# A load order over two DMA queues, other hands for the key copies, and V's block sums put in place by a DMA

### Which function is being tuned?

```python
k_sum = k.reshape(B, H, nb, block, D).max(axis=3)
v_sum = v.reshape(B, H, nb, block, D).mean(axis=3)
scores_l = scale * np.matmul(q, k.transpose(0, 1, 3, 2))           # |i - j| < 16 only
scores_s = scale * np.einsum('bhsd,bhnd->bhsn', q, k_sum) + np.log(block)
a = softmax(np.concatenate([scores_l_m, scores_s], axis=-1))
x = np.matmul(a, np.concatenate([v, v_sum], axis=2))               # attention
h = x @ w_in
x = (h * (1.0 / (1.0 + np.exp(-1.702 * h)))) @ w_out               # feed-forward
out[token] = gate * (np.maximum(x @ w1[e], 0.0) @ w2[e])           # its expert e
```

### Which lines change?

- The second stretch of keys is loaded from ScalarE's queue, at the start of the program; SyncE loads the first stretch, the first queries, the third stretch, and then V, ahead of the other queries. The late keys, weights 1 to 3, the late queries and the gate's weights are issued later than before.
- Of the four PSUM-to-`kT` copies of an early key stretch ScalarE makes three and VectorE one (before: two and two); VectorE takes the block maxima of a stretch after the copy of the next.
- The block sums of V are copied once per batch from PSUM to `vsum`, and one DMA per batch spreads them into all four `vwin` buffers. Before, ScalarE made four copies per batch.
- The late keys' transposes use PSUM banks 4, 6, 6, 7, 6, 7 (before: 4, 6, 6, 6, 6, 6) and wait for other evacuations.
- At the end of the first batch's loop, the weight splits, the context of group 7 and its `xhi` and `xlo` stand earlier in their engines' programs; beside the feed-forward steps ScalarE's `turned_weights` stands before `g_hi`. The second batch's block sums are formed one step later (slot 6).

```diff
 (SyncE)
             load_keys(0)
-            load_keys(1)
             load_q(0)
             load_keys(2)
-            load_q(1)
             for n in range(ST // 2):
                 load_values(n)
-            load_q(2)
+            load_q(1)
...
+            load_q(2)
             load_q(3)
+            def load_sums(b):
+                sp.wait_ge(vs_sb, b + 1)
+                sp.dma_start(vwin[LOC:KEYS, :, :], vsum[LOC:KEYS, :].unsqueeze(1).broadcast_to([NSUM, RING, DM])
+                             ).then_inc(sums_in, 16)
+            load_sums(0)
             for i in range(FAST):
-                if i % 2 == 0:
-                    load_q(i // 2 + RING)
                 if RING <= i:
                     load_window(i)
-                if i in (2, 4, 6):
-                    load_keys(ST // 2 + i // 2 - 1)
-                if i in (3, 5, 7, 9):
-                    load_weights((i - 3) // 2)
+                if i in (0, 2):
+                    load_q(i // 2 + RING)
+                if i in (4, 8):
+                    load_weights(i // 4 - 1)
+                if i in (7, 9, 11):
+                    load_keys(ST // 2 + (i - 7) // 2)
+            load_weights(2)
+            load_q(ST)
+            load_weights(3)
             for n in range(ST // 2, ST):
                 load_values(n)
+            for p in range(ST + 1, ST + RING):
+                load_q(p)
 (ScalarE)
+            act.dma_start(kst[:, 1, :, :], kv_src[0][0, 1]).then_inc(k_in[1], 16)
...
-                for e in range(2):
-                    dst, src = turned_keys(n, 0, e, KEY_BANKS[n], range(PAIRS))
+                for r, e in ((0, 0), (0, 1), (1, 0)):
+                    dst, src = turned_keys(n, r, e, KEY_BANKS[n], range(PAIRS))
...
             for i in range(FAST):
+                if i == FAST - 3:
+                    split_in(0)
+                if i == FAST - 2:
+                    split_out(0)
                 if i >= 5:
                     context_high(i - 5, 5 + (i - 5) % 2)
+                if i == FAST - 1:
+                    context_high(DEEP - 1, 6)
...
                 exponent(i)
-                if 3 <= i < 3 + RING:
+                if i == 2:
                     act.wait_ge(vs_ps, ST)
-                    act.wait_ge(pads, 1)
-                    act.copy(vwin[LOC:KEYS, i - 3, :], ps[0:NSUM, 7, :]).then_inc(sums_ok, 1)
+                    act.copy(vsum[LOC:KEYS, :], ps[0:NSUM, 7, :]).then_inc(vs_sb, 1)
 (VectorE)
-            for n in range(ST // 2):
-                keys(n)
+            keys(0)
+            keys(1)
+            key_max(0)
+            keys(2)
+            key_max(1)
+            key_max(2)
             for i in range(FAST):
                 score(i, 1, 0)
+                if i == FAST - 1:
+                    context_low(i - 5, 5 + (i - 5) % 2)
+                    maximum(i)
+                    context_low(DEEP - 1, 6)
...
-            context_low(DEEP - 1, 6)
 (TensorE)
             def late_keys(n, half):
                 at = ST // 2 + 2 * (n - ST // 2) + half
+                bank = late_bank(at)
                 pe.wait_ge(k_in[n - ST // 2], 32)
-                if at == ST // 2:
+                if bank == 4:
                     pe.wait_ge(pt_ok, DEEP)
-                else:
-                    pe.wait_ge(kt_sb, 2 * at)
-                    pe.wait_ge(ktv_sb, 2 * at)
+                elif at == ST // 2 + 2:
+                    late_evacuated(2)
+                elif at == ST // 2 + 4:
+                    late_evacuated(3)
+                elif at == ST // 2 + 3:
+                    pe.wait_ge(pt_ok, DEEP + 2)
+                elif at == ST // 2 + 5:
+                    pe.wait_ge(xlo_ok, DEEP + 2)
...
             for i in range(FAST):
...
+                if i == FAST - 1:
+                    pe.wait_ge(xlo_ok, i - 5)
+                    context(i - 4, 5 + (i - 4) % 2)
                 scores(i, 1, 0)
...
                 if n == SUMS_SLOT:
-                    pe.wait_ge(pt_ok, turn_group(n) + 1)
+                    pe.wait_ge(xlo_ok, context_group(n) + 1)
                     for i in range(ST // 2):
                         late_values(i)
```

More of the change, by code:

```diff
@@ L190, in attention_gelu_ffn_routed_experts @@
         wg_landed = sem("wg_landed")
-        pads, sums_ok, va_ok, lg_sb = map(sem, ("pads", "sums_ok", "va_ok", "lg_sb"))
+        pads, sums_in, va_ok, lg_sb = map(sem, ("pads", "sums_in", "va_ok", "lg_sb"))
         kt_ps, kt_sb, ks_done, vs_ps, vs_sb = map(sem, ("kt_ps", "kt_sb", "ks_done", "vs_ps", "vs_sb"))
@@ L271, in attention_gelu_ffn_routed_experts, with by_act_keys, by_dve_keys @@
         LATE_KEYS = {0: 3, 1: 4, 2: 5}
-        SUMS_SLOT = 5
+        SUMS_SLOT = 6
         def late_bank(at):
-            return 4 if at == ST // 2 else 6
+            return (4, 6, 6, 7, 6, 7)[at - ST // 2]
+        def by_act_keys(first):
+            return 3 * ST // 2 if first else 3 * ST // 2 + 2 * ST
+        def by_dve_keys(first):
+            return ST // 2 if first else ST // 2 + 2 * ST
         TURN_SLOTS = {NF + 1 + i: i for i in range(TPC)}
@@ L301, in load_keys @@
                 if n >= ST // 2:
-                    sp.wait_ge(kt_ps, n - ST // 2 + 1)
+                    sp.wait_ge(kt_ps, ST // 2)
                 sp.dma_start(kst[:, n % (ST // 2), :, :], kv_src[0][n // (ST // 2), n % (ST // 2)]
@@ L331, in _ @@
                 load_window(g)
+            load_q(2)
             load_q(3)
+            def load_sums(b):
[3 more added lines that the diff above has]
+            load_sums(0)
             for i in range(FAST):
-                if i % 2 == 0:
-                    load_q(i // 2 + RING)
                 if RING <= i:
                     load_window(i)
-                if i in (2, 4, 6):
-                    load_keys(ST // 2 + i // 2 - 1)
-                if i in (3, 5, 7, 9):
-                    load_weights((i - 3) // 2)
-                if i == 8:
-                    sp.dma_start(wg[:, :, :], w_gate.rearrange("(k p) e -> p k e", p=P)).then_inc(wg_landed, 16)
+                if i in (0, 2):
[7 more added lines that the diff above has]
+            load_weights(3)
             for n in range(ST // 2, ST):
                 load_values(n)
+            for p in range(ST + 1, ST + RING):
+                load_q(p)
+            sp.dma_start(wg[:, :, :], w_gate.rearrange("(k p) e -> p k e", p=P)).then_inc(wg_landed, 16)
             def load_raw1(e, half):
@@ L372, in _ @@
                     load_q(query_pair(n) + RING)
+                if n == SUMS_SLOT:
+                    sp.wait_ge(o_ps, FAST)
+                    load_sums(1)
                 if n in (NF + 1, 2 * NF + 1):
@@ L454, in keys_of @@
                 after(pool, s_ps, g - 1)
-                pool.wait_ge(kt_sb, ST if g < GB else 3 * ST)
-                pool.wait_ge(ktv_sb, ST if g < GB else 3 * ST)
+                pool.wait_ge(kt_sb, by_act_keys(g < GB))
+                pool.wait_ge(ktv_sb, by_dve_keys(g < GB))
                 pool.tensor_copy(kcat[:, u, :, 0:LOC], kT[:, :, g * QG:g * QG + LOC]).then_inc(kc_ok, 1)
@@ L557, in keys @@
                     act.wait_ge(pads, 1)
-                for e in range(2):
-                    dst, src = turned_keys(n, 0, e, KEY_BANKS[n], range(PAIRS))
+                for r, e in ((0, 0), (0, 1), (1, 0)):
+                    dst, src = turned_keys(n, r, e, KEY_BANKS[n], range(PAIRS))
+                    if r == 1:
+                        act.wait_ge(ktv_sb, n + 1)
                     act.copy(dst, src).then_inc(kt_sb, 1)
@@ L614, in _ @@
                     query(i // 2 + 1, 0)
-                if i == FAST - 1:
-                    context_high(DEEP - 1, 6)
                 exponent(i)
-                if 3 <= i < 3 + RING:
+                if i == 2:
                     act.wait_ge(vs_ps, ST)
-                    act.wait_ge(pads, 1)
-                    act.copy(vwin[LOC:KEYS, i - 3, :], ps[0:NSUM, 7, :]).then_inc(sums_ok, 1)
[L623 to L626, removed]
+                    act.copy(vsum[LOC:KEYS, :], ps[0:NSUM, 7, :]).then_inc(vs_sb, 1)
             def step(n):
@@ L634, in step @@
                         act.wait_ge(vs_ps, ST + ST // 2)
+                        act.wait_ge(sums_in, 16)
                         act.copy(vsum[LOC:KEYS, :], ps[0:NSUM, 7, :]).then_inc(vs_sb, 1)
@@ L642, in step @@
                     act.activation(sig[:, u, :], ps[:, u, :], ACT.Sigmoid, scale=1.702).then_inc(sig_ok, 1)
+                if turn_group(n) is not None:
+                    turned_weights(turn_group(n), 7)
                 if c == NC_ - 1 and 1 <= f <= TPC // 2:
@@ L652, in step @@
                     context_high(context_group(n), 7)
-                if turn_group(n) is not None:
-                    turned_weights(turn_group(n), 7)
                 if query_pair(n) is not None:
@@ L660, in step @@
                     late_keys(LATE_KEYS[n], 1)
[L661 to L665, removed]
                 if c == NC_ - 1 and 1 <= f <= TPC // 2:
```

(61 more changed lines are left out.)

### Where does the old version spend its time?

One profiled execution on the slowest core, in us unless ns is written; L12 is line 12 of the kernel. 1 busy time (PEld: TensorE's weight loads), 2 busy tenths in 40 slices (PEclk: granted clock), 3 DMA queues, 4 the chain that ended last, 5 costly groups with the idle time before them and its releaser, 6 DMA issues.

```text
span 596.1 us, 10102 instructions
## 1 busy us (share of the span) xinstructions
PE 551.1 (92%) x3244; PEld 441.4 (74%) x3245; DVE 322.8 (54%) x529; ACT 292.3 (49%) x482; POOL 127.7 (21%) x191
## 2 busy tenths in 40 slices
PE   4976798989998999999999999989999999999984
PEld 3354676778786778788888888867788888888763
DVE  6466865566665664664536667573727122147620
ACT  3486555666665664664444456433535122246420
POOL 4574212222222222210000010002413112123120
PEclk9998999999998997999999999999999999999997
DMA  9989543333434231232431940107915411116200
GB/s 234 222 191 211 142 120 84 85 85 88 116 98 153 82 89 35 76 101 77 143 100 53 354 158 1 70 15 274 362 56 193 165 35 53 35 40 269 85 20 22
DMA packets 88532, 71.41 MB, mean 120 GB/s; under 512 B 34415, under 2 KB 71279, under 8 KB 88496
## 3 DMA queue, kind: packets, MB, share of 16 engines
q1 hardware_dynamic: 85936, 63.34, 36.6%
q0 software_dynamic: 2560, 7.61, 3.6%
HBM read 64.63 MB, written 7.08 MB: 120 GB/s over the span
## 4 chain that ended last, share of the span: by engine, by line
PE 65%; issue 16%; DVE 8%; ACT 6%; POOL 3%; DMA 1%; DVEq 0%; ACTq 0%; POOLq 0%
PE ps L1180 54%; PE ps L1174 5%; PE ps L1357 2%; POOL sc L465 1%; PE ps L1204 1%; ACT ex L584 1%; PE ps L1248 1%; POOL pn L472 1%; PE ps L1228 1%; ACT ex L581 1%; DVE sm L849 1%; DVE w1s L1124 1%; DVE gf L909 1%; DMA kst<-in_k_dram 1%; DVE kT L798 1%
## 5 line engine op out<-in xcount | busy, mean ns | idle before, releaser
L1180 PE MATMUL ps<-xhi,wi_hi 128*128 128x512 f32 x192 | 78.3, 408 | 3.1 <-DVE xlo L825 3.1
L1180 PE MATMUL ps<-wo_hi,g_hi 128*128 128x512 f32 x192 | 78.4, 408 | 0.0
L1180 PE MATMUL ps<-xlo,wi_hi 128*128 128x512 f32 x192 | 76.8, 400 | 0.0
L1180 PE MATMUL ps<-xhi,wi_lo 128*128 128x512 f32 x192 | 76.7, 399 | 0.0
L1180 PE MATMUL ps<-w1s,xs_hi 128*128 (+1 forms) x240 | 75.6, 396 | 1.0 <-DVE xs_lo L1017 1.0
L1180 PE MATMUL ps<-wo_hi,g_lo 128*128 128x512 f32 x192 | 75.2, 392 | 0.0
L1180 PE MATMUL ps<-wo_lo,g_hi 128*128 128x512 f32 x192 | 74.8, 390 | 0.0
L869 DVE TENSOR_TENSOR wo_lo<-wo,wo_hi 128x512 fp32r<-128x512 f32 x48 | 39.8, 830 | 32.1 <-ACT wo_hi L603 31.4
L909 DVE TENSOR_TENSOR gf<-ps,sig 128x512 f32<-128x512 f32 x48 | 33.1, 691 | 42.0 <-ACT sig L642 41.9
L1180 PE MATMUL ps<-w_hi,hT_hi 128*128 (+1 forms) x120 | 49.5, 413 | 3.9 <-DVE hT_lo L1022 3.2
L911 DVE TENSOR_TENSOR g_lo<-gf,g_hi 128x512 fp32r<-128x512 f32 x48 | 33.2, 692 | 33.4 <-ACT g_hi L648 33.4
(11 more groups left out here) (198 smaller groups left out, 1000.0 us busy)
## 6 DMA issues: line engine op xcount, KB each, us to landing
wi<-in_moe_w_in_dram SPq DMA_DIRECT2D x48, 256.0 KB, 3.4
wo<-in_moe_w_out_dram SPq DMA_DIRECT2D x48, 256.0 KB, 2.7
over_xhi<-in_moe_w_dram SPq DMA_DIRECT2D x10, 1024.0 KB, 6.0
over_xlo<-in_moe_w_dram SPq DMA_DIRECT2D x20, 512.0 KB, 6.6
vwin<-in_v_dram SPq DMA_DIRECT2D x20, 192.0 KB, 3.4
kst<-in_k_dram SPq DMA_DIRECT2D x6, 512.0 KB, 5.6
qst<-in_q_dram SPq DMA_DIRECT2D x12, 256.0 KB, 5.4
vst<-in_v_dram SPq DMA_DIRECT2D x6, 512.0 KB, 6.8
```

Source lines behind the costliest of these rows:

```text
L1180: last = pe.matmul(dst, lhs[x], rhs[y], start=start and i == 0, stop=stop and i == 2)
```

### How long did it take before?

| | us |
|---|---|
| Time, median of 3 runs | 598.68 (598.48 to 599.0) |
| Profiled execution | 597.97 |
| Its span | 596.1 |
| TensorE matmuls busy | 551.1 (92%) |
| VectorE busy | 322.8 (54%) |
| ScalarE busy | 292.3 (49%) |
| GpSimd busy | 127.7 (21%) |

### What happened to the run time?

Change in run time: -2.3%.

The changed kernel takes 585.97 us, median of 5 runs (582.26 to 587.23), against 598.68 us before; the ratio is 0.9769 with a 95% interval of 0.9739 to 0.9799.

The account below looks back on a forecast made before the run. The prediction took the pipeline over the engines to set the opening's pace, with TensorE busy behind it. Terms of 2, 1 to 2, 2, 0.5 to 1 and zero us summed to about 6 us: 592.7 us, range 589.0 to 597.0.

Parts of the forecast that it names:

- the change acts on the opening alone: Whole kernel: TensorE is busy almost without a break behind the first 72 us, so the opening's gain shifts the whole rest.
- four waits that it touches: Opening: TensorE's waits for the copied block sums, the last `xlo`, VectorE's late-key copies and the late block sums; about 6 us.
- The block sums' copies in the first loop: First batch's loop: of four ScalarE copies of 0.57 us, three vanish and one moves to an idle moment; about 2 us.
- The loop's end: End of first batch's loop: hidden(0) waits 3.1 us for the last `xlo`; the new order gives 1 to 2 us.
- The late keys: Late keys' transposes: the second bank removes a 3.4 us wait, but VectorE still makes its copies; 2 us counted.
- The start: Early key copies and maxima: counted zero, with a loss of up to 1 us if the first keys land later.
- The late block sums' wait: TensorE's 1.5 us wait before the late block sums: a gain of 0.5 to 1 us.
- The strongest way to the other side: First keys land late, and later-issued late keys and weights make TensorE wait in the first steps: 600.5 us; slower 0.06.

### Why the prediction fell short

The prediction said: behind 72 us TensorE is busy almost without a break, so the change acts on the opening alone, and four waits that it touches are worth 6 us. The direction was right. The step that failed is that the change acts on the opening alone. The main cause of the measured gain is that TensorE waits less for the engines that feed it, in the opening and, as much again, behind it. In the traces the kernel gained 8.0 us up to the feed-forward step `hidden(3)`, where TensorE waits less for the block sums, for `xlo` and for the late keys. It gained 7.7 us more from there to `hidden(20)`, where TensorE's waits for ScalarE's copies of `pt` fell from 6.5 to 0.6 us. Of this second half the prediction had counted 0.5 to 1 us, and that makes most of the miss. The other part of the miss is one of size: it had counted 5 to 6 us for the opening's 8.0.

**Behind the opening.** Beside the feed-forward steps ScalarE copies the turned attention weights, `pt`, out of PSUM, and TensorE cannot go on in bank 7 until it has. TensorE waited 6.5 us for them before and 0.6 us after. The longest such wait shows how, in the kernel before (timeline of ScalarE and of the waiting matmul; start us, us, engine, line, operation, idle before):

```profile
179.82 1.28 ACT L584 ACT_TABLE_LOAD   x1 [0.17 <-POOL sc L465]
181.12 0.60 ACT L584 ACTIVATE ex<-sc 128x480 f32<-128x480 f32 x1
181.74 1.28 ACT L642 ACT_TABLE_LOAD   x1
183.03 0.60 ACT L642 ACTIVATE sig<-ps 128x512 f32<-128x512 f32 x1
184.39 0.62 ACT L648 CAST g_hi<-gf 128x512 fp32r<-128x512 f32 x1 [0.76 <-DVE gf L909]
184.91 0.58 ACT L589 COPY pt<-ps 120x512 f32<-120x512 f32 x1
...
185.54 1.11 PE L1174 MATMUL ps<-ident,x 128*128 128x128 f32 x4 [2.61 <-ACT pt L589]
```

and after:

```profile
170.61 0.60 ACT L663 ACTIVATE sig<-ps 128x512 f32<-128x512 f32 x1
171.10 0.58 ACT L610 COPY pt<-ps 120x512 f32<-120x512 f32 x1
171.74 0.66 PE L1200 MATMUL ps<-ident,x 128*128 128x128 f32 x4 [0.57 <-ACT pt L610]
```

Before, the copy stood behind `g_hi`, which waits 0.76 us for VectorE, and began 1.88 us after the sigmoid; now it fills that wait and begins 0.49 us after it. That is 1.39 of the 2.04 us by which this wait shrank; for the rest ScalarE was less late when it came to the sigmoid. (Two table loads of 1.28 us stand in ScalarE's way there too; the change leaves them in.) The Trainium skill, "PSUM — Partial Sum Buffer", section "Engine vs sequencer instructions", calls ScalarE's queue a strict FIFO; the trace agrees, as the ready `pt` sat out the 0.76 us behind `g_hi`. The prediction did not count this reordering at all. The longest wait also brought a stretch at a lower clock, 0.66 on average (columns: stretch, length, PE, PEld, DVE, ACT, POOL, granted clock, DMA share, GB/s), and TensorE's next matmuls took 0.63 instead of 0.39 us; between the same steps the changed kernel kept 1.00:

```profile
185.00:190.00 5.00, 4.46 (x16) 3.69 (x16) 1.99 (x3) 2.12 (x5) 0.00 (x0) 0.66 0.49 154
```

The reordering is one of two cures for one lateness. With it alone on the kernel before, the time was 592.93 us against 598.83, the waits for `pt` were 1.1 us, and 7.0 us went from the stretch from hidden(3) to hidden(20). With the block sums alone moved to a DMA, which takes four copies of 2.17 us together off ScalarE beside an early feed-forward step, it was 596.95 against 599.85, and 4.3 us of that stretch went. In the changed kernel the reordering undone alone gave back 2.0 us of the stretch; both undone, with the late block sums back in their old step, gave back 6.6 of its 7.7 us and the three waits, 6.8 us, with a time of 593.81 us against the changed kernel's 585.97. Their single effects do not add: 7.0 and 4.3 us alone, 7.7 us together.

**The opening, term by term.**

- The block sums' copies in the first loop, forecast 2 us: right, in the traces. With `pt` again behind `g_hi` and the block sums again copied by ScalarE, all else as in the changed kernel, it took 22.1 us from the first context matmul to the first feed-forward one, against 20.1 in the changed kernel, both at the full clock for the first 17 us of it.
- The loop's end, forecast 1 to 2 us: too small. With its old order back in the changed kernel that stretch took 22.5 us against 20.1, which is 2.4 us (the time, 588.21 us against 585.97, stays within the spread). On top of it, the first step ran at the full clock. Before, TensorE waited 3.08 us ahead of it, and its matmuls took 0.63 us at first; after, it waited 1.07 us and they took 0.39 to 0.40 us. From hidden(0) to hidden(1) it took 5.54 us before and 4.25 after: 1.3 us that the prediction did not have. The first matmul of this step, before and then after:

```profile
55.20 0.64 PE L1180 MATMUL ps<-xhi,wi_hi 128*128 128x512 f32 x1 [3.08 <-DVE xlo L825]
```

```profile
50.77 0.47 PE L1206 MATMUL ps<-xhi,wi_hi 128*128 128x512 f32 x1 [1.07 <-DVE xlo L843]
```

- The late keys, forecast 2 us: 2.3 us between the traces, but only about half of it for the reason given. The 3.4 us wait for VectorE went; the next matmuls then waited 0.87 and 0.32 us. With the old banks back in the changed kernel the wait was 2.1 us, no longer 3.4, and the way to hidden(3) grew by 1.2 us, which the time does not show (584.06 us). The rest came with other parts: with `pt` behind `g_hi` and the block sums copied by ScalarE again, hidden(1) to hidden(3) took 17.3 us against 15.6, and TensorE waited 2.2 us for `pt` there.
- The start, forecast 0 with a loss of up to 1: the first context matmul stands at 30.72 us against 30.73. The number is right by another path, and so partly by luck. The prediction let the third stretch's copies wait for TensorE and ScalarE add one copy more. In the trace the first keys came late: the first transpose began at 6.22 us against 5.09, the third stretch's at 9.96 against 9.86. ScalarE's nine copies then ran without a gap from 8.20 to 13.91 us, and the last maximum began at 13.94 us against 13.89. The Trainium skill, "Trainium Kernel Development and Optimization", section "Key Constraints", says that all queues share the same 16 DMA engines and several issuers save only issue time; these two starts agree, as the second queue brought no keys earlier.
- The late block sums' wait, forecast 0.5 to 1 us: 1.6 us between the traces.

By these, the 15.7 us of the traces are 8.0 in the opening (2.0 + 2.4 + 1.3 + 2.3), 1.6 at the late block sums, and 6.1 beside the later steps, which were not forecast. Of the 6.1 us 4.4 are the waits for `pt` themselves, from 5.0 to 0.6 us; the rest lies for the most part in the low clock behind the longest of them, as hidden(18) to hidden(19) took 8.63 us before and 7.63 after.

The strongest way to the other side was that the first keys land late and that late keys and weights make TensorE wait. The first keys did land late, at no cost; the second half did not come about: TensorE's waits from 30 to 350 us name no load of keys or weights.

What stays open is how 12.7 us of the medians divide, as against 15.7 us of the traces: the runs of one kernel spread by 5 us, and only one execution of each kernel has a trace. No run undoes the load order or the new split of the key copies alone; that they gave nothing is read from the start of the first context matmul.

### What carries over to other kernels?

A TensorE that is 92% busy can still wait in a stretch that looks full, and such waits count: 5.9 us less of them went with 7.7 us here. List its waits over the whole span, not only over the stretch that the change seems aimed at. In an engine's program, put the copy that TensorE waits for ahead of one that itself waits for another engine; on the kernel before, two moved lines were worth 5.9 us. When two parts cure the same wait, undoing one shows little, and only undoing both, or adding each alone, shows what they are worth.

### What was not expected of the hardware?

The granted clock decides some microseconds from run to run. The changed kernel ran in 582.26 us at a mean granted clock of 0.984 and in 585.67 to 587.23 us at 0.972 to 0.975. In the traces, time is lost in short stretches at half level (1.2 GHz against 2.4). Before, such a stretch came right behind the wait for `xlo` (54 to 60 us; columns as above, the clock is the third number from the end):

```profile
54.00:57.00 3.00, 1.80 (x5) 1.45 (x6) 2.44 (x10) 2.64 (x9) 1.53 (x2) 0.72 1.29 177
57.00:60.00 3.00, 3.00 (x19) 2.17 (x18) 1.51 (x3) 1.26 (x2) 0.00 (x0) 0.71 1.16 282
```

and after, with the shorter wait, there was none:

```profile
51.00:54.00 3.00, 3.00 (x22) 2.21 (x22) 2.56 (x8) 2.93 (x7) 0.99 (x1) 1.00 0.98 260
```

With `pt` put back behind `g_hi`, whose first loop is the same code as the changed kernel's, one came inside that loop, behind the wait for the block sums' DMA:

```profile
30.00:36.00 6.00, 4.36 (x44) 3.30 (x46) 2.35 (x7) 2.48 (x10) 3.27 (x7) 0.62 0.85 200
```

and that loop took 22.0 us where the changed kernel's took 20.1, although its wait there was the same 2.22 us with the clock at 1.00 behind it. The Trainium skill, "TensorE: Matmul & The Clock Gate", section "Part 1: The HAM clock gate", describes the low clock as the default that activity lifts; the first of these cases fits, since the low stretch followed the long wait. But no wait here brings the low clock for certain, and it comes without one. The longest wait of the kernel before in the feed-forward steps was followed by matmuls of 0.39 us, at the full clock:

```profile
70.73 0.63 PE L1174 MATMUL ps<-ident,kst 128*128 128x128 f32 x4 [3.36 <-DVE kT L808]
```

And behind `hidden(22)` the clock fell with no wait of TensorE near, after 32 matmuls of 8 columns each that took 3.96 us together; in the changed kernel:

```profile
210.00:215.00 5.00, 5.00 (x17) 4.14 (x17) 1.54 (x5) 2.27 (x3) 1.57 (x2) 0.53 0.38 105
```

From hidden(22) to hidden(24) both kernels took 20.0 us in their traces, and the changed kernel with the loop's end or the banks of before took 16.9 us, with no such stretch. So a short wait costs its own length and, in some runs, the low clock behind it; and two single traces can differ by 3 us where their programs do not.
